# Products of k by token with v in front of the masked scores' products, in each attention round

### What does this kernel compute?

```python
def _attn_ref(q, k, v):                        # 4 batches, 8 heads, 768 tokens, 64 features
    ...
    for t in range(S):
        state = gamma[None, :, None, None] * state + np.einsum('bhd,bhe->bhde', k[:, :, t], v[:, :, t])
        y[:, :, t] = scale * np.einsum('bhd,bhde->bhe', q[:, :, t], state)

def _moe_ref(x, w1, w2, w3, w_out):            # 3072 tokens, 512 -> 1024 -> 512
    a = x @ w1
    b = x @ w2
    h = a * b @ w3
    return h @ w_out

def _moe2_ref(x, w1, w2, w3, w_out):           # 3072 tokens, 512 -> 768 -> 512
    h = np.maximum(np.maximum(x @ w1, x @ w2), x @ w3)
    return h @ w_out
# output: _moe2_ref(_moe_ref(tokens of _attn_ref))
```

### Which lines change?

In `attend` the loop over k by token and v, with its waits for the old state to be consumed and for both halves of the decayed k, is placed in front of the loop over the masked scores and v. Both still follow the wait for v. The instructions and their signals are the same.

```diff
--- before.py
+++ after.py
@@ -653,20 +653,6 @@
                                                           skip_group_check=True)
                     mm.then_inc(inter_done, 1)
                 pe.wait_ge(v_loaded[i % 2], 16 * (i // 2 + 1))
-                for odd in range(2):
-                    for b in range(2):
-                        pe.wait_ge(masked, 4 * i + 2 * b + odd + 1)
-                        for half in range(2):
-                            cols = slice((2 * b + half) * P, (2 * b + half + 1) * P)
-                            for g in range(2):
-                                pair = 2 * half + g
-                                h = 2 * pair + odd
-                                mm = nc.tensor.matmul(bank[Y[odd]][g * DH:(g + 1) * DH, cols],
-                                                      v_sb[i % 2][:, b, h * DH:(h + 1) * DH],
-                                                      probs[i % 2][:, b, odd, pair * P:(pair + 1) * P],
-                                                      start=(cb == 0 and b == 0 and half == 0), stop=True,
-                                                      skip_group_check=True)
-                    mm.then_inc(y_done, 1)
                 if cb < CHUNKS - 1:
                     if turn > 0:
                         pe.wait_ge(state_ready, turn)
@@ -684,6 +670,20 @@
                                                       v_sb[i % 2][:, b, h * DH:(h + 1) * DH],
                                                       start=True, stop=True)
                     mm.then_inc(dstate_done, 1)
+                for odd in range(2):
+                    for b in range(2):
+                        pe.wait_ge(masked, 4 * i + 2 * b + odd + 1)
+                        for half in range(2):
+                            cols = slice((2 * b + half) * P, (2 * b + half + 1) * P)
+                            for g in range(2):
+                                pair = 2 * half + g
+                                h = 2 * pair + odd
+                                mm = nc.tensor.matmul(bank[Y[odd]][g * DH:(g + 1) * DH, cols],
+                                                      v_sb[i % 2][:, b, h * DH:(h + 1) * DH],
+                                                      probs[i % 2][:, b, odd, pair * P:(pair + 1) * P],
+                                                      start=(cb == 0 and b == 0 and half == 0), stop=True,
+                                                      skip_group_check=True)
+                    mm.then_inc(y_done, 1)
 
             scores(0)
             for i in range(K1 - 2, K1):
```

### What did one profiled run look like?

The page is one execution under the profiler, slowest core; times in us unless marked ns, Lnnn a source line. Parts: engine busy times, 40 slices in busy tenths (PEclk is TensorE's granted clock), DMA queues, the critical chain, the costliest instruction groups (busy, mean ns, idle before and its releaser), DMA issues.

```text
span 861.7 us, 13888 instructions
## 1 busy us (share of the span) xinstructions
PE 843.2 (98%) x5656; PEld 810.2 (94%) x5656; DVE 518.5 (60%) x929; ACT 259.4 (30%) x512; POOL 36.4 (4%) x34
## 2 busy tenths in 40 slices
PE   7989989999999999999999999999999999999998
PEld 5879979999999999899999999999999999988886
DVE  4849676884675665646664545775675685652220
ACT  4546552230121211234653410220120121123331
POOL 0026440000000000000000000000000000000000
PEclk9999999999999999999999999999999999999999
DMA  9659973113121133266655231131131131435531
GB/s 371 275 185 375 351 275 104 37 70 115 74 110 70 41 108 132 79 215 207 205 185 171 118 111 37 37 110 38 37 110 38 37 110 38 147 127 173 171 125 64
DMA packets 48510, 115.97 MB, mean 135 GB/s; under 512 B 3904, under 2 KB 28480, under 8 KB 46528
## 3 DMA queue, kind: packets, MB, share of 16 engines
q1 hardware_dynamic: 47296, 113.01, 37.1%
q10 hardware_dynamic: 1152, 2.10, 0.7%
HBM read 75.24 MB, written 39.85 MB: 134 GB/s over the span
## 4 chain that ended last, share of the span: by engine, by line
PE 92%; DVE 3%; DMA 2%; issue 1%; ACT 1%; ACTq 1%; SPq 0%; DVEq 0%
PE bank L594 29%; PE bank L595 29%; PE bank L596 29%; PE bank L628 2%; PE bank L664 2%; PE bank L682 1%; DMA kt_sb<-qkv 1%; DVE xs_lo L1059 1%; PE bank L649 1%; DMA wf_raw<-wf_scratch 1%; DVE wf_lo L1059 1%; ACTq L854 1%; DVE temp L1170 0%; ACT kt_sb L864 0%; DVE h_set L1170 0%
## 5 line engine op out<-in xcount | busy, mean ns | idle before, releaser
L594 PE MATMUL bank<-xs_hi,m_hi 128*128 128x384 f32 x504 | 168.6, 335 | 0.9 <-DVE h_set L1170 0.9
L596 PE MATMUL bank<-xs_hi,m_lo 128*128 128x384 f32 x504 | 168.4, 334 | 0.0
L595 PE MATMUL bank<-xs_lo,m_hi 128*128 128x384 f32 x504 | 168.4, 334 | 0.0
L594 PE MATMUL bank<-xs_hi,w_hi 128*128 128x384 f32 x448 | 150.0, 335 | 2.1 <-DVE h_set L1170 1.2
L595 PE MATMUL bank<-xs_lo,w_hi 128*128 128x384 f32 x448 | 149.7, 334 | 0.0
L596 PE MATMUL bank<-xs_hi,w_lo 128*128 128x384 f32 x448 | 149.7, 334 | 0.0
L1170 DVE TENSOR_TENSOR temp<-temp,bank 128x384 f32<-128x384 f32 x152 | 83.4, 552 | 68.5 <-PE bank L596 68.4
L1170 DVE TENSOR_TENSOR h_set<-h_set,bank 128x384 f32<-128x384 f32 x140 | 77.4, 553 | 64.2 <-PE bank L596 58.6
L594 PEld LDWEIGHTS bank<-xs_hi,m_hi 128*128 128x128 f32 x504 | 94.6, 188 | 1.9 <-DVE xs_lo L1059 1.7
L595 PEld LDWEIGHTS bank<-xs_lo,m_hi 128*128 128x128 f32 x504 | 94.6, 188 | 0.0
L596 PEld LDWEIGHTS bank<-xs_hi,m_lo 128*128 128x128 f32 x504 | 94.6, 188 | 0.0
(11 more groups left out here) (78 smaller groups left out, 1190.5 us busy)
## 6 DMA issues: line engine op xcount, KB each, us to landing
h_scratch<-h_set SPq DMA_DIRECT2D x56, 384.0 KB, 2.9
h_raw<-h_scratch SPq DMA_DIRECT2D x32, 384.0 KB, 3.6
h_raw<-h_scratch SPq DMA_DIRECT2D x8, 1152.0 KB, 6.2
k_sb<-qkv SPq DMA_DIRECT2D x12, 512.0 KB, 6.5
q_sb<-qkv SPq DMA_DIRECT2D x12, 512.0 KB, 7.2
v_sb<-qkv SPq DMA_DIRECT2D x12, 512.0 KB, 6.0
x_scratch<-x_out SPq DMA_DIRECT2D x8, 768.0 KB, 5.2
x_raw<-x_scratch SPq DMA_DIRECT2D x4, 1536.0 KB, 7.4
```

The source lines that it names most:

```text
L594: nc.tensor.matmul(dst, w_hi, v_hi, start=first, stop=False, skip_group_check=True)
L595: nc.tensor.matmul(dst, w_hi, v_lo, start=False, stop=False, skip_group_check=True)
L596: return nc.tensor.matmul(dst, w_lo, v_hi, start=False, stop=last, skip_group_check=True)
```

### What were the times without the change?

| | |
|---|---|
| median of 3 runs | 864.77 us (863.92 to 865.41) |
| profiled execution | 863.52 us, its span 861.7 us |
| PE busy | 843.2 us (98%) |
| DVE, ACT, POOL busy | 518.5, 259.4, 36.4 us |
| chain that ended last | PE 92%, DVE 3%, DMA 2% |
| one eviction of y on ACT, 128x512 | 0.60 us, two in a round |
| DMA between 48 and 135 us | 25.67 MB, mean 295 GB/s |

### Faster or slower?

The kernel needs nearly the same time, 0.37% more.

The changed kernel took 866.99 us (median of 11 runs, 865.51 to 870.56); the kernel before, beside it, 864.77 us (11 runs, 862.63 to 866.10). The ratio is 1.0037, 95% interval 1.0024 to 1.0051: slower by 0.37%. The ratios in this text are not the quotients of the two medians (here that is 1.0026, or 2.22 us), and where the two say different things both are given. Medians and ratios are of the fast runs; one execution of 2982.18 us, in the last experiment, is a slow one and is left out.

A forecast was written before the change was run, and what follows sets the result against it. In twelve attention rounds TensorE works almost without a gap, loads close behind, so delay reaches the end. 1.9 + 0.8 + about 0.5 - 1.0, some 2.2 us of slowdown, gave 867.0 us, between 865.4 and 868.8.

The forecast's parts named there:

- The masked products never wait: Round 0: masked products, which ran in front of 3.62 us of idle time, now follow the wait, adding 1.90 us.
- A usual round stays level: Usual rounds: 3.02 us of scores and state products cover ScalarE's eviction, about 0.7 us, and decay, 2.02 us.
- The round that opens the second pair of batches waits 0.8 us: That round has no state products to fill the decay, so it waits about 2.8 - 2.0 = 0.8 us.
- A late wait of up to 2 us for k, less the early delay: Late round, k landing at 112.45 us: 2 us would open, less what earlier delay covers; about 0.5 us in the sum.
- Delayed rounds swallow about 1 us of small load waits: Attention rounds made late by the change absorb small waits for loads, together about 1 us taken off the sum.
- The 2.16 us of idle time in front of the last round's state products is VectorE's and stays: Last round: the 2.16 us of idle time is VectorE's and moves with the scores, so it swallows no delay.
- the prediction's strongest way to no slowdown: Loads keep landing at old times, so late waits swallow nearly all early delay: 865.3 us; within 0.2% had chance 0.34.

The follow-up runs named there:

- the last experiment: ScalarE's first decay of k moved in front of its eight stores: in the kernel before 864.24 us, ratio 0.9993; in the changed kernel 865.29 us, ratio 1.0004.

### Why the kernel became slower, and where the prediction stood

The main cause is round 0. There PE waits for the first k by token, whose decay ScalarE starts only after it has issued the eight stores of the folded weights. The masked products used to run inside that wait; now they follow it. With the new order in round 0 alone the kernel took 1.0023 times the time before (1.0007 to 1.0039), 2.0 us; with it in all other rounds alone 1.0011 (0.9999 to 1.0024). With the wait taken out, by the decay put in front of the stores, the changed kernel took 1.0004 (0.9990 to 1.0018) where the plain change took 1.0037 (1.0024 to 1.0051).

So the order of round 0 costs time, clear of the noise, and without that wait the changed kernel can't be told from the kernel before. Two things are not shown. The share of the other rounds is open: the intervals of the two parts overlap, and by the medians the parts cost 2.40 and 1.65 us where the whole change costs 2.22. And taking the wait out also took out the lower clock behind it (the granted clock was 1.00 in round 0 of both kernels with the early decay), so that experiment doesn't tell the two apart.

The prediction was 867.0 us, from 1.9 + 0.8 + about 0.5 - 1.0 us on top of the time before; 866.99 us were measured. Its steps:

- The masked products never wait, so behind the wait they add their 1.90 us. Right within the noise: 2.0 us (0.6 to 3.4) by the run with round 0 alone. The two traces seem to say more, since round 0 grew from 12.86 to 16.70 us, but part of that is not the order. From the first product with k of round 0 to the scores of round 3 TensorE works without a gap, and at the full clock that work is 6.78 us in the old order and 8.68 us in the new (0.93 + 1.99 + 1.03 + 1.90 + 0.93 us by the chain before, and once more 1.90). In the old order it took 8.48 us (the kernel before) and 9.48 us (only round 0 left in the old order). In the new order it took 9.97 us (round 0 alone), 10.24 us (rounds 0 to 5), 11.26 us (all rounds, with the masked products of round 0 made a second time in front) and 11.44 us (the change). So the lower clock cost 1.70 and 2.70 us in the old order, 1.29, 1.56, 2.58 and 2.76 us in the new: a spread from one execution to the next, which the order doesn't explain. It goes with when the clock fell. In the kernel with round 0 alone in the new order it fell while TensorE still idled (granted clock 0.74 from 58 to 60 us, 0.50 from 60 to 62 us), and was back at 1.00 from 66 us, 3 us after the work began. In the changed kernel it was 0.97 from 58 to 60 us, and 0.50 from 60.7 to 66.1 us, when TensorE worked nearly all the time.
- A usual round stays level, since the decay ends just before the state products do. Right where the loads are in time: 5.85 us in both orders. Where they are not, a wait opens: 0.59 us in round 3 with only round 0 in the old order.
- The round that opens the second pair of batches waits 0.8 us. Right: 0.70 us after the change, 0.71 us with round 0 left in the old order.
- A late wait of up to 2 us for k, less the early delay. Seen, and it varies: 0.81 and 2.99 us in the slowest execution of the changed kernel, 0.79 and 0.60 us with only round 0 in the old order. Behind the 2.99 us the granted clock was 0.50 from 118.9 to 124.3 us, which took more time again.
- Delayed rounds swallow about 1 us of small load waits. This step was wrong. With the new order in round 0 alone the waits in front of late scores grew from 0.71 to 2.18 us, and the delay was still whole at the end of the stage (2.58 us at round 3, 2.77 us at the first MoE product). In the other traces with the new order in round 0 and the late decay it grew on that way: from 2.38 to 3.12 us with rounds 0 to 5, from 3.27 to 4.37 us with the masked products of round 0 made twice, from 3.19 to 7.32 us in the slowest run of the change. Without this term the sum would have been 2.7 to 3.2 us, and the ratios do give 2.0 + 0.95 us for the two parts and 3.2 us for the whole. The medians, 2.2 us apart, hide that; the interval, 2.1 to 4.4 us, holds both.
- The 2.16 us of idle time in front of the last round's state products is VectorE's and stays. The first half is right: in the traces of all eight kernels (before, after and the six of the experiments) the wait ends 0.10 to 0.11 us after VectorE's update of the state. But it got shorter: 0.80 us after the change and 1.14 to 1.15 us in the three other traces with the new order in the late rounds, against 1.26 to 2.60 us in the four with the old one. With the products with k first, the masked products run while VectorE makes the update. The two means are 1.06 and 1.92 us, so the new order seems to win about 0.9 us here. That is read from single traces; the new order in the last rounds alone was not tried.

So it is partly luck that the median came out at 867.0 us: the prediction took off 1 us for a reason that failed, and did not have a gain of about that size at the other end of the stage.

Why the loads didn't absorb the delay: SP issues the v and k by token of round 2 when both kinds of products of round 0 are done. The changed kernel put that off from 63.36 to 66.21 us (63.55 us with only round 0 in the old order), and the queue ran low. Stretches of the kernel before (us, PE, PEld, DVE, ACT and POOL busy, granted clock, DMA share, GB/s),

```profile
61.40:63.20 1.80, 1.72 (x33) 1.64 (x34) 0.43 (x1) 1.80 (x6) 0.00 (x0) 0.60 1.01 406
63.20:66.20 3.00, 3.00 (x37) 2.88 (x40) 1.57 (x3) 2.23 (x9) 0.83 (x1) 0.67 1.05 364
66.20:68.20 2.00, 2.00 (x52) 1.83 (x54) 2.00 (x5) 0.00 (x0) 1.68 (x2) 1.00 1.06 405
68.20:70.20 2.00, 2.00 (x54) 1.93 (x51) 1.17 (x4) 1.20 (x2) 0.00 (x0) 1.00 1.01 412
```

and of the changed one:

```profile
60.70:66.10 5.40, 5.31 (x64) 5.02 (x64) 1.12 (x2) 0.85 (x2) 0.00 (x0) 0.50 1.00 393
66.10:68.10 2.00, 2.00 (x32) 1.99 (x32) 0.51 (x1) 1.89 (x7) 0.46 (x1) 0.85 0.61 197
68.10:70.10 2.00, 2.00 (x63) 1.71 (x62) 2.00 (x5) 1.53 (x6) 2.00 (x2) 1.00 0.74 274
```

The DMA engines were full at 405 and 412 GB/s there, and gave 197 and 274 GB/s after the change. A dip right behind round 0 stands in all four traces with the new order in round 0 and a late decay (lowest 2 us stretch 94 to 268 GB/s), and in neither of those with the early one. The kernel with only round 0 in the old order has a shallower one later, 277 GB/s from 72 to 74 us. The Trainium skill, in "DMA: Bandwidth & Descriptors", section "Anatomy of one DMA — SWDGE (gpsimd) path", says that DMA engines don't wait on semaphores: the issuing sequencer waits before it dispatches. The trace agrees for SP: the load of v is issued at 66.21 us, just behind the last masked product. So the prediction's strongest way to no slowdown, loads that keep their old times and hold the pace, fell in this direction: the delay moved the loads too. That the dip is why nothing was swallowed is argued from these traces; the new order with the loads freed from the masked products was not tried.

In the other direction the loads do hold the pace. With the old order and the early decay, 2.65 us were gained at the scores of round 2, 3.43 us at those of round 3, and none was left at the first MoE product (77.39 us in both traces, 0.9993 in time). That trace has 1.74 us of waiting for k in front of round 2's scores and 2.60 us in front of the last round's state products.

### What carries over to other kernels?

Before two independent blocks are swapped, ask which of them can wait and what runs inside that wait: the block with no wait of its own belongs in front, and the cost of the swap is that block's time in each round where the wait is real. The block that is put behind may fill another wait there, as it seems to in the last round. Look at the first round by itself, since its producer may queue behind work of another stage. And ask what is issued when the blocks end: a delay that also puts off the loads is not absorbed by them, although making the same place faster may bring nothing.

### What was not expected?

- TensorE's clock. In round 0 of the kernel before the granted clock was 0.60 and 0.67 in the stretches behind 3.62 us of idle time, and in the changed kernel 0.50, the lower of its levels (1.2 of 2.4 GHz), for 5.4 us behind 5.75 us. The longer idle time didn't make the loss: with 4.11 us the cost was 2.58 us, with 6.60 us 1.29 us. Shorter idle times were followed by the lower clock as well, in the kernels with the early decay: 0.50 from 71.7 to 73.5 us behind 2.50 us (new order), 0.56 from 123.9 to 125.8 us behind 2.60 us (old order). The Trainium skill, in "TensorE: Matmul & The Clock Gate", section "Part 1: The HAM clock gate (the "warmup" mystery)", says that how many matmuls run at the lower clock at the start differs between runs of the same kernel. No kernel was traced twice here; in the middle of these kernels the traces fit it, with 1.70 and 2.70 us behind the same order of round 0.
- Eight stores issued by ScalarE took 5.42 us of its sequencer in the changed kernel (53.10 to 58.52 us; 5.20 to 6.28 us over the six traces with the late decay), and the decay behind them started at 58.63 us though its k had landed by 48.21 us, when GpSimd began its half.
- The 3.62 us of idle TensorE time in round 0 could be removed without a measurable gain (0.9993, 0.9975 to 1.0011), while 1.90 us of work put behind it cost 2.0 us.
